# A three-part transformer kernel on one core: scaled key copies taken out, row sums from the exponential, value products of the local attention one step later, expert projections between its steps

**Profile.** One profiled execution on the slowest core, in us unless ns is written; L12 is line 12 of the kernel. 1 busy time (PEld: TensorE's weight loads), 2 busy tenths in 40 slices (PEclk: granted clock), 3 DMA queues, 4 the chain that ended last, 5 costly groups with the idle time before them and its releaser, 6 DMA issues.

```text
span 481.0 us, 7618 instructions
## 1 busy us (share of the span) xinstructions
PE 443.0 (92%) x3124; PEld 376.1 (78%) x3124; DVE 194.7 (40%) x382; ACT 173.5 (36%) x375; POOL 81.0 (17%) x79
## 2 busy tenths in 40 slices
PE   1567799999978899999999999999999999999996
PEld 1356698889856798898988888888888888888885
DVE  5899316577467426545234143231111111111110
ACT  1275414666557633776232132223011113011112
POOL 3476700000033350200053333000000000000000
PEclk9998599999979999999999999999999999999999
DMA  8733202960002424400022241001000001000002
GB/s 289 258 104 89 77 0 67 319 211 1 3 1 67 148 96 114 150 0 2 1 67 83 98 148 45 0 1 65 23 0 0 1 0 68 20 1 0 0 1 87
DMA packets 14402, 32.58 MB, mean 68 GB/s; under 512 B 1728, under 2 KB 2768, under 8 KB 14368
## 3 DMA queue, kind: packets, MB, share of 16 engines
q1 hardware_dynamic: 13712, 29.50, 19.2%
q0 software_dynamic: 656, 2.60, 1.8%
HBM read 25.80 MB, written 3.15 MB: 60 GB/s over the span
## 4 chain that ended last, share of the span: by engine, by line
PE 84%; DVE 6%; DMA 3%; ACT 2%; issue 2%; POOL 1%; SPq 1%; ACTq 0%; DVEq 0%
PE ps L959 20%; PE ps L961 20%; PE ps L960 20%; PE ps L1033 6%; PE ps L1021 3%; PE ps L952 3%; PE ps L937 3%; DMA vT<-in_v_cols 2%; PE ps L1006 2%; DVE neg_row_max L691 2%; PE ps L913 2%; PE ps L1007 2%; PE ps L1041 1%; DVE k_win L686 1%; ACT probsT L534 1%
## 5 line engine op out<-in xcount | busy, mean ns | idle before, releaser
L816 DVE SCALAR_TENSOR_TENSOR h_lo<-ps,h_hi 128x512 fp32r<-128x512 f32 x48 | 33.2, 691 | 140.1 <-ACT h_hi L565 139.5
L565 ACT ACTIVATE h_hi<-ps 128x512 fp32r<-128x512 f32 x48 | 28.8, 601 | 142.7 <-PE ps L961 142.4
L959 PE MATMUL ps<-h_hi,w2b_hi 128*128 128x512 f32 x156 | 61.6, 395 | 0.0
L961 PE MATMUL ps<-h_hi,w2b_lo 128*128 128x512 f32 x156 | 61.3, 393 | 0.0
L960 PE MATMUL ps<-h_lo,w2b_hi 128*128 128x512 f32 x156 | 60.7, 389 | 0.0
L1033 PE MATMUL ps<-v_exp,probsT 128*128 128x65 f32 x336 | 43.2, 270 | 0.0
L1033 PEld LDWEIGHTS ps<-v_exp,probsT 128*128 128x128 f32 x336 | 41.1, 192 | 0.4
L768 DVE TENSOR_REDUCE neg_max<-ps 128x1 f32<-128x768 f32 (+5 forms) x48 | 29.5, 620 | 23.3 <-PE ps L1009 22.9
L959 PE MATMUL ps<-y_hi,wf_hi 128*128 128x512 f32 x96 | 38.0, 396 | 0.0
L961 PE MATMUL ps<-y_hi,wf_lo 128*128 128x512 f32 x96 | 37.7, 393 | 0.0
L960 PE MATMUL ps<-y_lo,wf_hi 128*128 128x512 f32 x96 | 37.7, 393 | 0.0
(11 more groups left out here) (138 smaller groups left out, 880.9 us busy)
## 6 DMA issues: line engine op xcount, KB each, us to landing
w_stage<-in_v_rows SPq DMA_DIRECT2D x24, 192.0 KB, 3.2
stage<-in_w_up SPq DMA_DIRECT2D x8, 512.0 KB, 3.9
w_stage<-in_w_down SPq DMA_DIRECT2D x16, 256.0 KB, 3.7
kT<-in_k_cols SPq DMA_DIRECT2D x8, 400.0 KB, 5.1
vT<-in_v_cols SPq DMA_DIRECT2D x8, 384.0 KB, 11.0
q_b<-q_a SPq DMA_DIRECT2D x16, 192.0 KB, 3.1
out_t<-out_sb SPq DMA_DIRECT2D x12, 256.0 KB, 2.0
qT<-in_q_cols SPq DMA_DIRECT2D x2, 1024.0 KB, 9.6
```

The lines of the kernel that those rows point to most:

```text
L565: nc.scalar.activation(h_hi[:, n % 2, :], bank(4 + n % 2), ACT.Relu).then_inc(h_hi_made, 1)
L816: nc.vector.scalar_tensor_tensor(h_lo[:, n % 2, :], bank(4 + n % 2), 0.0, h_hi[:, n % 2, :], ALU.max, ALU.subtract).then_inc(h_ready, 1)
L959: mm(out, w_hi, x_hi, start=start, stop=False, skip_group_check=True)
L961: return mm(out, w_lo, x_hi, start=False, stop=stop, skip_group_check=True)
```

**Starting point.**

| what | us |
|---|---|
| time, median of 3 runs (range) | 482.99 (479.92 to 483.14) |
| profiled execution: its own time / its span | 482.84 / 481.0 |
| TensorE busy over the span | 443.0 (92%) |
| from 0 to 12: TensorE / VectorE / ScalarE busy | 1.41 / 6.28 / 1.28 |
| from 20 to 60 (local attention of batch 0) | 27.39 / 30.78 / 22.76 |
| from 60 to 72 | 12.00 / 1.65 / 2.18 |
| from 136 to 150 (local attention of batch 1 starts) | 10.57 / 9.73 / 10.04 |
| from 150 to 172 | 19.77 / 11.64 / 13.95 |
| batch 0's expert projections begin / the query projections begin | 59.25 / 67.16 |

**Task.**

```python
def _attn_ref(q, k, v):                    # 2 batches, 8 heads, 768 positions, 64 wide
    block, window = (32, 16)
    k_sum = k.reshape(B, H, nb, block, D).max(axis=3)
    v_sum = v.reshape(B, H, nb, block, D).mean(axis=3)
    scores_l = scale * np.matmul(q, k.transpose(0, 1, 3, 2))     # kept where |i - j| < window
    scores_s = scale * np.einsum('bhsd,bhnd->bhsn', q, k_sum)
    scores_s = scores_s + np.log(block)
    scores_all = np.concatenate([scores_l_m, scores_s], axis=-1)
    scores_all = scores_all - np.max(scores_all, axis=-1, keepdims=True)
    a = np.exp(scores_all)
    a = a / (np.sum(a, axis=-1, keepdims=True) + 1e-09)
    return np.matmul(a, np.concatenate([v, v_sum], axis=2))
def _moe_ref(x, w_gate, wq, wk, wv, wo):   # 4 experts 64 wide, top 2, causal attention in each
...
def _moe2_ref(x, U, V, w_ch1, w_ch2):      # token mixing of rank 32, then relu MLP 512 -> 2048 -> 512
...
```

**Modification.** The scaled copies of the keys (k_win) go: the scores read kT and key_max, which makes two matmuls of 96 and 24 columns of each one of 120, and the scale moves into the exponential, with a second small VectorE operation per row maximum (neg_scaled). The exponential gives the row sums itself (accum_out). VectorE copies the transposes of the odd parity out of PSUM, ScalarE those of the even one; VectorE divides the odd parity in both batches (in batch 1 GpSimd did both), and both parities of the first item. The value products of item s - 3 stand at the head of step s on TensorE, followed by the transposes of item s - 2, the scores of item s and, from step 5, an expert projection, in both batches; VectorE's xT_lo and the odd copy stand ahead of the sums and the maxima. The transposes of the block sums of v follow the transposes of the first item, and the second part of the queries of batch 0 is loaded behind v's columns. At the end of batch 0 the sums of the next batch's first item stand ahead of the mixing's low part.

```diff
--- before.py
+++ after.py
...
@@ -231,13 +230,22 @@
 
             return (4, 6, 5)[j]
 
+        def pool_divides(b, m, par):
+
+            return par == 0 and (b > 0 or m > 0)
+
+        def divided_before(b, m, par, on_pool):
+
+            order = [(n, k, q) for n in range(B) for k in range(NI) for q in range(PAR)]
+            return sum(pool_divides(*item) == on_pool for item in order[:order.index((b, m, par))])
+
         def score_bank(m, par):
 
             return 2 * (m % 2) + par
 
         def v_bank(b, i):
 
-            return (7, 1)[i % 2] if b == 0 else (7, 7, 7, 1, 7, 1)[i]
+            return (7, 7, 7, 1, 7, 1)[i]
 
         def q_bank(pair):
 
...
@@ -315,13 +323,18 @@
                     sp.wait_ge(local_pv_done, b * NI)
                 for p in range(PAIRS):
                     sp.dma_start(kT[:, p, :], k_cols[b, p]).then_inc(keys_loaded[p], 16)
-                for part, (t0, t1) in enumerate(((0, HALF), (HALF, S))):
+                def queries(part, t0, t1):
                     sp.dma_start(qT[:, :, t0:t1], q_cols[b, :, :, t0:t1].rearrange("r p s -> p r s")
                                  ).then_inc(q_loaded[part], 16)
+
+                queries(0, 0, HALF)
                 if b > 0:
+                    queries(1, HALF, S)
                     sp.wait_ge(qk_done, b * 2 * GQK)
                 for p in range(PAIRS):
                     sp.dma_start(vT[:, p, :], v_cols[b, p]).then_inc(vcols_loaded[p], 16)
+                if b == 0:
+                    queries(1, HALF, S)
                 for t in range(NT):
                     if t >= V_RING:
                         sp.wait_ge(local_pv_done, b * NI + t // 2 - 1)
...
@@ -427,9 +440,12 @@
                 step(nc.gpsimd.tensor_tensor(lo, stage[:, i % 2, 0:width], hi, ALU.subtract))
                 if i + 2 < len(items):
                     load_item(i + 2)
-                normalise(0, i, 0)
+                if 0 < i < KC:
+                    divide(0, i, 0)
                 if i == KC - 1:
                     pool.sem_inc(weights_split, 1)
+                    divide(0, KC, 0)
+                    divide(0, KC + 1, 0)
 
                     step(nc.gpsimd.memset(causal[:], 0.0))
                     select(causal[:], ALU.is_ge, NEG, 0, [[-1, P]], 1)
@@ -450,8 +466,7 @@
             pool.sem_inc(mixing_made, 1)
 
             for m in range(NI):
-                for par in range(PAR):
-                    normalise(1, m, par)
+                divide(1, m, 0)
 
             pool.wait_ge(scores_done, B * NI * PAR)
             pool.wait_ge(local_pv_done, B * NI)
@@ -474,22 +489,22 @@
             copy = ACT.Copy
 
             def local_exp(b, m, par):
-                act.wait_ge(row_max_made, b * NI * PAR + PAR * m + par + 1)
+                act.wait_ge(scaled_max, b * NI * PAR + PAR * m + par + 1)
                 if m >= 2:
                     act.wait_ge(probsT_done, b * NI * PAR + PAR * (m - 2) + par + 1)
                 for p in range(PAIRS):
                     last = nc.scalar.activation(local_probs[:, m % 2, par, p, :],
                                                 bank(score_bank(m, par), KEYS * p, KEYS * p + KEYS), ACT.Exp,
-                                                bias=neg_row_max[:, m % 2, par, p:p + 1])
+                                                bias=neg_scaled[:, m % 2, par, p:p + 1], scale=SCALE,
+                                                accum_out=den[:, m % 2, par, p:p + 1])
                 last.then_inc(probs_ready, 1)
 
-            def local_evacuate(b, m, par):
-                act.wait_ge(probsT_done, b * NI * PAR + PAR * m + par + 1)
+            def local_evacuate(b, m):
+                act.wait_ge(probsT_done, b * NI * PAR + PAR * m + 1)
                 if m >= 1:
                     act.wait_ge(local_pv_done, b * NI + m)
-                nc.scalar.activation(local_probsT[0:KEYS, par, :, :],
-                                     bank(4 + par)[0:KEYS, :].rearrange("p (c q) -> p c q", c=PAIRS), copy
-                                     ).then_inc(probsT_ready, 1)
+                nc.scalar.activation(local_probsT[0:KEYS, 0, :, :], bank(4)[0:KEYS, :].rearrange("p (c q) -> p c q", c=PAIRS),
+                                     copy).then_inc(even_ready, 1)
 
             def summary_rows(b, s):
                 if s == 0:
@@ -576,17 +591,16 @@
                     if 0 <= step - 3 < NI:
                         x_high(b, step - 3)
                     if 0 <= step - 2 < NI:
-                        local_evacuate(b, step - 2, 0)
-                        local_evacuate(b, step - 2, 1)
+                        local_evacuate(b, step - 2)
                     if step == 2:
                         for s in range(V_RING):
                             summary_rows(b, s)
-                    if b > 0 and step >= 5:
-                        v_copy(b, step - 5)
+                    if step >= 6:
+                        v_copy(b, step - 6)
                     if step < NI and not (b > 0 and step < 2):
                         local_exp(b, step, 0)
                         local_exp(b, step, 1)
-                for i in range(0 if b == 0 else 4, NI):
+                for i in range(3, NI):
                     v_copy(b, i)
                 q_high(b, 0)
                 q_high(b, 1)
@@ -638,7 +652,7 @@
         @block.vector
         def _(dve):
 
-            logs, rest = [], math.log(BLOCK)
+            logs, rest = [], math.log(BLOCK) / SCALE
             for _ in range(3):
                 bits = struct.unpack("<I", struct.pack("<f", rest))[0] & 0xFFFF0000
                 logs.append(struct.unpack("<f", struct.pack("<I", bits))[0])
@@ -664,14 +678,6 @@
                                         kT[:, p, WINDOW:WINDOW + S].rearrange("p (n k) -> p n k", k=BLOCK),
                                         AX.X, ALU.max).then_inc(key_max_made, 1)
 
-            def first_keys(b, s):
-                dve.wait_ge(key_max_made, (b + 1) * PAIRS)
-                if b > 0:
-                    dve.wait_ge(scores_done, b * NI * PAR)
-                nc.vector.tensor_scalar_mul(k_win[:, s, :, WK:KEYS], key_max[:], SCALE).then_inc(summary_keys, 1)
-                if s < 2:
-                    key_window(b, s)
-
             def value_sums(b, p):
                 dve.wait_ge(vcols_loaded[p], (b + 1) * 16)
                 if b > 0 and p == 0:
@@ -679,33 +685,33 @@
                 nc.vector.tensor_reduce(v_sums[:, p // 2, p % 2, WK:KEYS],
                                         vT[:, p, :].rearrange("p (n k) -> p n k", k=BLOCK), AX.X, ALU.add).then_inc(sums_made, 1)
 
-            def key_window(b, t):
-
-                if t >= K_RING:
-                    dve.wait_ge(scores_done, b * NI * PAR + PAR * (t // 2 - 1))
-                nc.vector.tensor_scalar_mul(k_win[:, t % K_RING, :, 0:WK], kT[:, :, QT * t:QT * t + WK], SCALE
-                                            ).then_inc(kwin_ready, 1)
-
             def local_max(b, m, par):
                 dve.wait_ge(scores_done, b * NI * PAR + PAR * m + par + 1)
                 nc.vector.tensor_reduce(neg_row_max[:, m % 2, par, :],
                                         bank(score_bank(m, par), 0, PAIRS * KEYS).rearrange("p (c k) -> p c k", c=PAIRS),
                                         AX.X, ALU.max, negate=True).then_inc(row_max_made, 1)
+                dve.wait_ge(row_max_made, b * NI * PAR + PAR * m + par + 1)
+                nc.vector.tensor_scalar_mul(neg_scaled[:, m % 2, par, :], neg_row_max[:, m % 2, par, :], SCALE
+                                            ).then_inc(scaled_max, 1)
+
+            def odd_evacuate(b, m):
+                dve.wait_ge(probsT_done, b * NI * PAR + PAR * m + 2)
+                if m >= 1:
+                    dve.wait_ge(local_pv_done, b * NI + m)
+                nc.vector.tensor_copy(local_probsT[0:KEYS, 1, :, :], bank(5)[0:KEYS, :].rearrange("p (c q) -> p c q", c=PAIRS)
+                                      ).then_inc(odd_ready, 1)
 
             def local_sums(b, m):
-                for par in range(PAR):
-                    dve.wait_ge(probs_ready, b * NI * PAR + PAR * m + par + 1)
-                    nc.vector.tensor_reduce(den[:, m % 2, par, :], local_probs[:, m % 2, par, :, :], AX.X, ALU.add
-                                            ).then_inc(den_summed, 1)
-                dve.wait_ge(den_summed, PAR * (b * NI + m + 1))
+                dve.wait_ge(probs_ready, PAR * (b * NI + m + 1))
                 nc.vector.tensor_scalar_add(den[:, m % 2, :, :], den[:, m % 2, :, :], EPS).then_inc(den_made, 1)
                 dve.wait_ge(den_made, b * NI + m + 1)
                 nc.vector.reciprocal(rden[:, m % 2, :, :], den[:, m % 2, :, :]).then_inc(rden_made, 1)
-                if b == 0:
-                    dve.wait_ge(rden_made, b * NI + m + 1)
-                    view = local_probs[:, m % 2, 1, :, :]
```

(114 more changed lines are left out.)

**Outcome.** New time over old: 1.0132, so slower.

The changed kernel took 487.15 us (median of 4 runs, 486.91 to 487.85); the kernel before 482.93 (479.92 to 483.14). The ratio is 1.0132 with a 95% interval of 1.0095 to 1.0169; it is not the quotient of the two medians, which is 1.0087. Three of the four runs of the kernel before took 482.9 to 483.1 us and one 479.92; its profiled execution took 482.84. The profiled execution of the changed kernel took 486.99 us with a span of 485.2.

What follows compares the result with a forecast made beforehand. Local attention was taken as bound by a loop over engines, not TensorE alone. Batch 0 gaining about 3 us and batch 1 losing about 8 made it about 5 slower: 487.9 us, range 478 to 494.

Steps and rivals of the forecast that it cites:

- the loss in batch 1: Batch 1: projections already between the steps; later mixing, longer scores and block-sum transposes, and the loop lose about 8 us.
- the loop: Local attention, ScalarE and VectorE queues: one turn takes 6.0 to 7.2 us; three turns per batch lose 2 to 5.
- scores and block sums: Batch 1's local stage: scores and block-sum transposes add 2 us.
- The delay of the mixing: Batch 1: mixing starts about 2.3 us later, behind the longer scores and the sums.
- The split scores: TensorE, local attention: 32 more score matmuls an item cost 0.7 us at the fast rate, up to 1.6 where slow.
- The accumulation: ScalarE's local exponentials: 2.13 us in a turn, more if the accumulation costs time; no size given for the extra.
- a gain of 3: Batch 0: 7.9 us of projections mostly hidden, less about 3.5 for a later step 2 and 2 of loop.
- 3.5 us had been set down for this: Batch 0: step 2 starts about 3.5 us later, from slow scores and block sums behind the first division.

**Why the prediction was right.**

The forecast was 487.9 us with the loss in batch 1, and 487.15 was measured; the place and the loop were forecast rightly, and that the total came so close is partly luck (see the last point). The main cause of the outcome is the order of VectorE's and ScalarE's queues in the local attention: it stretches batch 1's local stage (from its first transposes to its query projections) from 32.99 to 41.25 us. With xT_high and xT_low one place earlier and the projections' copies ahead of the exponentials, and all the work of the change kept, that stage took 34.27 us and the kernel 472.25 (0.9834 of the kernel before, 0.9778 to 0.989).

- **The loop was right.** The forecast said that xT_high (behind the previous exponentials), xT_low, the odd copy and the division would stand ahead of the next maximum, for a turn of 6.0 to 7.2 us. The exponentials began 6.56 us apart in every turn of both batches. Moving xT_high and xT_low alone made that 5.23 in two of batch 1's three turns and 5.72 in the third.
- **Batch 1 was right in size, and incomplete in its parts.** About 8 us of loss were forecast; 9.2 came: 0.9 in the mixing, 0.9 up to the third item's exponentials, 4.1 in three turns (from 144.93 to 164.63 instead of 144.79 to 160.37) and 3.25 behind the last exponentials. The terms of the forecast (mixing, scores and block sums, loop) thus came to 5.9 us; the last term was not in its sum. There the second expert projection waits 3.16 us for a PSUM bank, whose copy is queued on ScalarE behind the exponentials, and then, after that idle time, TensorE goes on slowly: the value products behind it took 1.98 us instead of 1.15, the lower of TensorE's two levels (1.2 GHz), and the granted clock from 150 to 172 us was 0.89 against 1.00 before. The delay of the mixing was forecast at 2.3 us and was 0.9.
- **The split scores were priced too high.** The forecast had 0.7 us an item at the fast rate and up to 1.6 slow. From the first score matmul to the mask behind it the kernel before took 0.98 us and the changed one 1.26 in the fast case; in the slow group of batch 0's third item it was 1.81 and 2.28.
- **The accumulation was seen but not sized.** The sum took 2.13 us for eight exponentials, "more if the accumulation costs time". From the first start to the last end it was 2.84, and with the accumulation (and so the row sums) left out the turn fell by the same 0.7 us, from 6.56 to 5.85. Without it the kernel took 479.86 us (0.999 of the kernel before) and batch 1's stage 37.54. On this loop that work costs 3.7 us; with both orders repaired it was still there, and the stage only 1.3 us over that of the kernel before, so it is not the cause by itself.
- **Batch 0 gained less than its projections, perhaps nothing.** Of 7.9 us of projections to be hidden, the forecast kept a gain of 3; 1.7 came in the two profiles. The third item's exponentials began at 29.94 instead of 29.59 us (3.5 us had been set down for this), three turns at 6.57 lost 1.6 more, and from the last exponentials to the query projections 3.7 us were won (15.81 instead of 19.49). Only two of the six projections ran ahead of the last item's transposes. Even the 3.7 us are in doubt: in the profile of the kernel before TensorE had a granted clock of 0.74 in that stretch, and with an unused tensor added, at 1.00, the same work took 16.16 us and the query projections began at 64.25, earlier than the 65.45 of the changed kernel. Here too the order cost most: with xT_high, xT_low and the projections' copies moved they began at 58.53.
- **The MLP was missed.** The forecast left it alone; it fell from 247.9 to 244.6 us. The cause is not the schedule: the new 64-byte tensor moves the big regions in SBUF. With those regions back in their old place the changed kernel took 489.4 us (1.0151 to 1.0249 of the kernel before) and its MLP 247.95; with the regions of the kernel before moved by an unused tensor of that size it took 476.15 us (0.9901 to 0.9934), its MLP 244.6. So the schedule alone costs about 7.5 us in the two profiles, 9.5 by the run in the old placement (the profile of the kernel before holds the slow stretch of batch 0), and 3.3 of it came back by accident. The forecast's total owes its closeness partly to luck: the MLP and the 3.25 us behind the last exponentials, two terms it did not have, nearly cancel, and the loss in its own terms of batch 1 (5.9 us instead of 8) was smaller, as was the gain in batch 0 (1.7 instead of 3).

What stays open: why the placement changes the matmuls' pace, and how the remaining 1.3 us of batch 1 divide between accumulation, scaling and split scores. No run moved one operand alone; in the old placement the products of h_hi with the two parts of w2b took 395 and 393 ns and that of h_lo with the first part 389, so the place of that part is not enough to explain it.

**What to carry to other kernels.**

Draw the closed loop before moving work off a busy engine: follow one item through every queue back to the same instruction, and count what stands in each queue ahead of it; here VectorE's busy time from 20 to 60 us fell from 30.78 to 24.47 us while batch 0's turn grew from 6.0 to 6.6. An operation that is not needed soon (here a split for a later projection, or a copy that frees a bank) belongs where its engine waits anyway, and moving these two kinds turned a ratio of 1.0132 into 0.9834. Before a gain is read off two profiles, look whether both ran at the same granted clock: one stretch at 0.74 instead of 1.00 made 3.3 us here. When stages without any wait change their time, compare the same instructions' mean first: it was placement, and an unused tensor reproduced it.

**What the runs showed of the hardware.**

- 64 bytes of SBUF a partition changed the pace of TensorE: matmuls of 512 columns in the MLP began on average 0.227 us apart in the new placement and 0.231 in the old, 3.3 us over the MLP, at a granted clock of 1.00 in both. The Trainium skill, page "TensorE: Matmul & The Clock Gate", section "Wait — 56ns, not 53.3ns?", gives 215.7 ns from start to start for back-to-back matmuls of 512 columns once warm; here, with a weight load for each matmul, both placements are slower than that.
- An exponential with an accumulator output is followed by a read instruction of 0.19 to 0.24 us that overlaps the next one; eight exponentials went from 2.13 to 2.84 us from the first start to the last end, and began 0.34 us apart instead of 0.24.
- A VectorE operation on four values a partition took 0.17 us in batch 1 and 1.78 us in batch 0, beside a GpSimd subtraction. VectorE and GpSimd in the kernel after:

```profile
28.13 1.78 DVE L694 TENSOR_SCALAR neg_scaled<-neg_row_max 128x4 f32<-128x4 f32 x1
```

```profile
28.05 1.83 POOL L440 TENSOR_TENSOR win_lo<-stage,win_hi 128x772 fp32r<-128x772 f32 x1
```

The scaling ends when the subtraction does (29.91 and 29.88 us); that it waits for it is read from these ends, and no run took the subtraction away. The key copies that the change removed were slow beside one too: two of them took 2.25 us in batch 0 at 36.18 us, beside a GpSimd subtraction, and 0.62 us in batch 1.
